# A new opening for a delta-rule attention kernel with two feed-forward layers: zero state, norms, W34 pieces and low parts arranged anew

## What was changed

- Group 0's first half no longer multiplies by the state, which is zero: no `k_state`, no product of q with the state, no subtraction on VectorE, and the state banks are begun by `add_state` itself instead of by identity matmuls over a cleared buffer.
- The norms of k come from the diagonals of the grams after their transposition (a square root on ScalarE), not from squares of k and a sum; the coefficients follow `system_rows`. v of group 0 is scaled on ScalarE by 32 multiplications; later groups are scaled on GpSimd behind its transposed copies.
- Five W34 pieces stand ahead of group 0, and three (24 matmuls) in its slots. The first two run in halves: both use the first half of `wo1`, then both the second.
- The low parts of w1 and w2 are made on GpSimd. GpSimd also copies two blocks of the inverse transposed (`turn_eights`, `turn_sixteen`), and the solve's products and reductions then run over contiguous innermost elements.
- Nine identity matmuls run on TensorE before the first grams; k and q of group 0 come in one transfer for each tile and half of the partitions. Loads stand in another order and several raw weights in other buffers.

```diff
+        FILLS = {(0, 0): 3, (0, 1): 3, (0, 2): 3, (0, 3): 3, (0, 4): 3, (0, 5): 3, (0, 6): 2, (0, 7): 2, (1, 0): 2}
+        FIRST_W34 = KF - 3
+        WARM = 9
+        assert sum(FILLS.values()) == 3 * KF
+
+        def parts(tt, slot):
+
+            if (tt, slot) not in FILLS:
+                return []
+            at = FIRST_W34 * KF + sum(FILLS[s] for s in FILLS if s < (tt, slot))
+            return [divmod(at + i, KF) for i in range(FILLS[tt, slot])]
...
...
-        raw = [wfirst[:, j, :, :] for j in (0, 1, 4, 5, 2, 3, 6, 7)]
+        raw = [three(t[:, g, :]) for t in (uu, ysb) for g in range(NP)]
+        raw += [wfirst[:, j, :, :] for j in range(8)]
         raw += [three(asb[:, :, :].rearrange("p a c -> p (a c)")[:, 0:DM]),
                 three(mfirst.rearrange("p a f t c -> p (a f t c)")[:, KF // 2 * DM:KF // 2 * DM + DM])]
-        raw += [wst[:, j, :, :] for j in range(2)] + [wraw[:, j, :, :] for j in range(4)]
+        raw += [three(msb[:, :, :, :].rearrange("p a b c -> p (a b c)")[:, j * DM:(j + 1) * DM]) for j in range(2)]
...
             def load_w3(f):
                 sp.dma_start(w3s[f], w3t[f]).then_inc(w3_in[f], 16)
 
-            for tt in range(2):
-                sp.dma_start(kqs[0:D, 0, 2 * tt:2 * tt + 2, :, :], kq[0, 0, :, tt]).then_inc(kq_in[0][tt], 16)
+            for tile in range(TPG):
+                sp.dma_start(kqs[0:D, 0, tile:tile + 1, :, :],
+                             kq[0, 0, :, tile // 2, tile % 2:tile % 2 + 1]).then_inc(kq_first[tile], 16)
             load_w3(0)
             sp.dma_start(wos[0], wo1[:, 0:4, :]).then_inc(wo1_in[0], 16)
             load_w3(1)
             load_v(0)
-            for f in range(2, 4):
+            for f in range(2, 5):
                 load_w3(f)
-            for j in range(KF):
+            for j in range(2 * KF):
                 load_w(j)
-            for f in range(4, 6):
-                load_w3(f)
-            for j in range(KF, 2 * KF):
-                load_w(j)
+            load_w3(5)
+            load_k(1)
             for f in range(6, KF):
                 load_w3(f)
-            sp.wait_ge(w34_done, TPG)
-            load_k(1)
+            sp.wait_ge(w34_done, 2)
             load_kq(1, 0)
+            sp.wait_ge(w34_done, 4)
             load_kq(1, 1)
             sp.wait_ge(w34_done, KF)
             load_v(1)
...
-            const(pool.memset(st[:, :, :], 0.0))
...
+            def turn_eights(n):
+                pool.wait_ge(solve, GSOLVE * n + EIGHTS0)
+                pool.sem_inc(pool_passed, 1)
+                pool.tensor_copy(row8(0, [DIAG16, 2], [HB, EB], [1, EB]),
+                                 col8(0, [DIAG16, 2], [1, EB], [HB, EB])).then_inc(rows8, 1)
+
+            def turn_sixteen(n):
+                pool.wait_ge(solve, GSOLVE * n + MERGED8)
+                pool.sem_inc(pool_passed, 1)
+                pool.tensor_copy(amat[:, 0:QB, QB:HB],
+                                 xt[:, QB:HB, QB:HB].rearrange("p j i -> p i j")).then_inc(rows16, 1)
+
+            def low_w(j):
+                pool.wait_ge(w_high, j + 1)
+                pool.sem_inc(pool_passed, 1)
+                pool.tensor_tensor(pieces[j][2], raw[j], pieces[j][1].bitcast(F32), ALU.subtract).then_inc(w_low, 1)
+
             for n in range(NG):
-                scale_v(n)
+                turn_eights(n)
+                turn_sixteen(n)
+                if n == 0:
+                    for j in range(2 * KF):
+                        low_w(j)
+                else:
+                    scale_v(n)
...
 
                 dve.wait_ge(gd_kept, TPG * (n + 1))
                 dve.transpose(amat[:, :, :], gd[:, :, :].rearrange("p s i -> p i s")).then_inc(solve, 1)
+
+            def coefficients(n, par):
+
+                dve.wait_ge(k_norm, n + 1)
+                dve.tensor_scalar(root[:, :], root[:, :], 1e-6, None, ALU.add).then_inc(coef, 1)
+                dve.wait_ge(coef, GCOEF * n + 1)
+                dve.reciprocal(inv[:, :], root[:, :]).then_inc(coef, 1)
+                dve.wait_ge(coef, GCOEF * n + 2)
+                dve.tensor_tensor(cb[:, :], inv[:, :], bet[:, n, :], ALU.mult).then_inc(coef, 1)
+                dve.wait_ge(coef, GCOEF * n + 3)
+                dve.tensor_tensor(ci[:, :], cb[:, :], inv[:, :], ALU.mult).then_inc(solve, 1)
                 if not static_below(n, 1):
                     dve.wait_ge(inverse, n)
-                dve.wait_ge(solve, GSOLVE * n + 1)
+                dve.wait_ge(solve, GSOLVE * n + 2)
                 dve.tensor_copy(steps_of(xt, 0, [HB + 1, HB]), ci[:, :]).then_inc(solve, 1)
-                dve.wait_ge(solve, GSOLVE * n + 2)
                 rows = steps_of(amat, 0, [DIAG8, HB // EB], [HB, EB], [1, EB])
                 dve.tensor_tensor(rows, rows, steps_of(ci, 0, [EB, HB // EB], [1, EB], [0, EB]),
                                   ALU.mult).then_inc(solve, 1)
+                dve.transpose(nrm[:, par, :], root[:, :]).then_inc(coef, 1)
 
             def substitute(n, rows):
 
 
             def eights_products(n):
 
...
                 for b in range(2):
-                    x22 = steps_of(xt, b * DIAG16 + EB * HB + EB, [0, EB], [HB, EB], [1, EB])
-                    dve.tensor_tensor(t[:, b], x22, z8[:, b].unsqueeze(3).to_broadcast([P, EB, EB, EB]),
+                    dve.tensor_tensor(t[:, b], row8(b, [0, EB], [HB, EB], [1, EB]),
+                                      z8[:, b].unsqueeze(2).to_broadcast([P, EB, EB, EB]),
                                       ALU.mult).then_inc(solve, 1)
 
             def eights_sums(n):
 
-                t = tmp[:, 0:2 * EB * EB * EB].rearrange("p (b k j i) -> p b k j i", b=2, k=EB, j=EB)
+                t = tmp[:, 0:2 * EB * EB * EB].rearrange("p (b k i j) -> p b k i j", b=2, k=EB, j=EB)
                 dve.wait_ge(solve, GSOLVE * n + EIGHTS + 2)
                 for b in range(2):
                     dve.tensor_reduce(steps_of(xt, b * DIAG16 + EB, [HB, EB], [1, EB]),
-                                      t[:, b].rearrange("p k j i -> p k i j"), AX_X, ALU.add,
-                                      negate=True).then_inc(solve, 1)
+                                      t[:, b], AX_X, ALU.add, negate=True).then_inc(solve, 1)
 
             def first_products(n, k0, j0, part):
 
...
 
             def right_hand(n, par, tt, g):
                 q = TPG * n + NP * tt + g
-                dve.wait_ge(ks_done, q + 1)
+                dve.wait_ge(ks_done, q + 1 - NP)
                 dve.wait_ge(v_scaled, n + 1)
                 tile = NP * tt + g
                 dve.tensor_tensor(rr[:, g, :], vs[:, par, tile * DM:(tile + 1) * DM], chain[g],
                 dve.wait_ge(cross, q + 1)
                 for bb in range(2):
                     rows = slice(64 * bb + HB, 64 * bb + C)
-                    ins = dve.tensor_tensor(rr[rows, g, :], rr[rows, g, :], chain[g][rows, :], ALU.subtract)
+                    before = vs[rows, 0, g * DM:(g + 1) * DM] if q < NP else rr[rows, g, :]
+                    ins = dve.tensor_tensor(rr[rows, g, :], before, chain[g][rows, :], ALU.subtract)
                 ins.then_inc(rhs2, 1)
-
-            def low_w(first, count):
...
-                elif f % 2 == 0:
-                    for j in range(2):
-                        dve.wait_ge(w34_sent[j], 16 * (KF // 2))
+                elif f == 0:
+                    dve.wait_ge(w_low, 2 * KF)
                 dve.tensor_tensor(msb[:, f // 2 % 2, f % 2, :], asb[:, f % 2, :], bbank[f % 2],
                                   ALU.mult).then_inc(product, 1)
...
-                right_hand(n, par, 0, 0)
-                right_hand(n, par, 0, 1)
+                if n > 0:
+                    right_hand(n, par, 0, 0)
+                    right_hand(n, par, 0, 1)
                 product_of(0, 0)
-                if first:
-                    keep_pt(0, 0, 2, first_gbank[2])
-                weights(0, 4)
-                if ahead:
-                    sum_squares(n + 1)
...
-                    coefficients(n + 1, nxt)
...
-                weights(4, 6)
...
-                weights(10, 6)
...
                 product_of(0, 4)
                 if ahead:
+                    coefficients(n + 1, nxt)
+                if ahead:
                     substitute(n + 1, range(1, EB))
                 product_of(0, 5)
-                if ahead and not first:
+                if ahead:
                     eights_first(n + 1)
                 low_x(n, 0, 0)
                 low_x(n, 0, 1)
...
-                if first:
-                    eights_first(n + 1)
-                    eights_products(n + 1)
...
-            dve.wait_ge(consts, 8)
-            keep_pt(0, 0, 0, first_gbank[0])
+            dve.wait_ge(consts, 7)
+            for tile in range(3):
+                keep_pt(0, 0, tile, first_gbank[tile])
+            system_rows(0)
             dve.wait_ge(beta_in, 16)
-            sum_squares(0)
-            keep_pt(0, 0, 1, first_gbank[1])
             coefficients(0, 0)
```

(160 more changed lines are left out.)

23 lines of the change are left out of this document (8 added, 15 removed).

## The computation

```python
def _attn_ref(q, k, v, beta) -> np.ndarray:
    B, H, S, D = q.shape          # 4, 8, 768, 48
    k_n = k / (np.linalg.norm(k, axis=-1, keepdims=True) + 1e-06)
    state = np.zeros((B, H, D, D), dtype=np.float32)
    for t in range(S):
        kt, vt, bt = (k_n[:, :, t], v[:, :, t], beta[:, :, t, None])
        y[:, :, t] = np.einsum('bhd,bhde->bhe', q[:, :, t], state)
        v_old = np.einsum('bhde,bhd->bhe', state, kt)
        state = state + bt[:, :, :, None] * np.einsum('bhd,bhe->bhde', kt, vt - v_old)

def _moe_ref(x, w1, w2, w3, w_out):        # x: 3072 x 384, d_ff 1024
    a = x @ w1
    b = x @ w2
    h = a * b @ w3
    return (h @ w_out)

def _moe2_ref(x, w_in, w_out, g_ln):
    h = x @ w_in
    e = np.exp(h - np.max(h, axis=-1, keepdims=True))
    solu = h * (e / (np.sum(e, axis=-1, keepdims=True) + 1e-09))
    ln = (solu - mu) / np.sqrt(var + 1e-06) * g_ln      # mu, var over d_ff
    return (ln @ w_out)

# reference(): attention, then _moe_ref, then _moe2_ref on its (B*S, H*D) output
```

## Baseline

| what | value |
|---|---|
| time, median of 3 runs | 813.81 us (811.75 to 815.58) |
| profiled execution | 811.5 us, its span 809.8 us |
| PE busy | 781.1 us (96%) |
| DVE busy | 491.3 us (61%) |
| ACT busy | 349.5 us (43%) |
| POOL busy | 37.4 us (5%) |
| PE busy, 0 to 10, 10 to 20, 20 to 30 us | 2.10, 9.63, 8.84 us |
| PE busy, 50 to 60, 60 to 70, 70 to 80 us | 8.65, 9.55, 8.67 us |
| PE busy, 80 to 90, 90 to 100 us | 8.16, 8.20 us; granted clock 1.00 and 0.66 |
| PE busy, 100 to 120, 120 to 140, 140 to 180 us | 19.30, 20.00, 40.00 us |
| identity matmuls into the state bank (L1416) | at 23.94, 1.55 us for 4 |
| grams of a tile (L1250) | 1.96 us for 32 records |
| strided reductions of the solve of group 0 (L913) | 2.00 and 3.84 us |
| first up products (L1341) | at 94.50 us |
| scalings of v on GpSimd from group 2 on | start every 69.00 us |

### One profiled run, no edit

How to read it: one execution, slowest core, us unless ns; L and a number is a source line. 1 busy time by engine, 2 the same in 40 slices (tenths; PEclk the granted TensorE clock), 3 DMA queues, 4 the chain that set the end, 5 groups by cost and what they waited for, 6 DMA issues and landing times.

```text
span 809.8 us, 22506 instructions
## 1 busy us (share of the span) xinstructions
PE 781.1 (96%) x9708; PEld 708.1 (87%) x9708; DVE 491.3 (61%) x806; ACT 349.5 (43%) x724; POOL 37.4 (5%) x66
## 2 busy tenths in 40 slices
PE   5999899999999999999999999999999999999995
PEld 5557799999999999999999998888799999999994
DVE  1986986696588487759622164443265666656652
ACT  4426335434523633453332344444245444454542
POOL 1100101000100100100000000000010000100000
PEclk9999899999999999999999999999999999999999
DMA  9960342035025004403101447640000000000000
GB/s 285 345 157 2 90 107 79 29 81 145 28 68 157 30 31 109 115 29 113 41 29 42 150 156 208 217 148 1 1 19 22 21 20 22 24 21 19 21 23 26
DMA packets 36552, 65.39 MB, mean 81 GB/s; under 512 B 3184, under 2 KB 25840, under 8 KB 35312
## 3 DMA queue, kind: packets, MB, share of 16 engines
q1 hardware_dynamic: 33888, 58.47, 24.3%
q10 hardware_dynamic: 2576, 5.60, 2.1%
HBM read 45.19 MB, written 18.87 MB: 79 GB/s over the span
## 4 chain that ended last, share of the span: by engine, by line
PE 90%; DVE 4%; DMA 3%; ACT 1%; issue 1%; ACTq 0%; DVEq 0%
PE ps L1341 25%; PE ps L516 12%; PE ps L493 12%; PE ps L480 12%; PE ps L1250 4%; PE ps L1354 4%; PE ps L1274 4%; PE ps L1300 3%; PE ps L1262 3%; PE ps L1302 3%; PE ps L505 2%; DMA mfirst<-in_wo 2%; PE ps L1311 2%; PE ps L1286 2%; PE ps L1325 1%; DMA m_dram<-msb 1%
## 5 line engine op out<-in xcount | busy, mean ns | idle before, releaser
L1156 ACT COPY asb<-ps 128x256 f32<-128x256 f32 x96 | 35.7, 371 | 149.4 <-PE ps L1341 148.7
L965 DVE TENSOR_TENSOR msb<-asb,ps 128x256 f32<-128x256 f32 x96 | 39.9, 416 | 87.0 <-ACT asb L1156 82.5
L516 PE MATMUL ps<-woh,uth 128*128 128x384 f32 x192 | 64.6, 337 | 2.3 <-DVE utl L442 2.3
L516 PE MATMUL ps<-woh,utl 128*128 128x384 f32 x192 | 64.5, 336 | 0.0
L516 PE MATMUL ps<-wol,uth 128*128 128x384 f32 x192 | 64.3, 335 | 0.0
L442 DVE TENSOR_TENSOR utl<-ps,uth 128x512 fp32r<-128x512 f32 x48 | 30.9, 685 | 49.5 <-ACT uth L342 49.5
L1341 PE MATMUL ps<-xh,w1h 128*128 128x256 f32 x288 | 57.4, 308 | 2.0 <-DVE msb L965 2.0
L1250 PE MATMUL ps<-kqs 48*64 48x128 f32 x768 | 48.2, 278 | 11.0 <-DMA kqs<-in_kq 7.9
L328 ACT ACTIVATE e<-ps,stats 128x1024 f32<-128x1024 f32 x24 | 26.8, 1116 | 69.8 <-DVE stats L409 69.8
L480 PE MATMUL ps<-mh,w34h 128*128 128x512 f32 x144 | 56.0, 389 | 0.0
L480 PE MATMUL ps<-ml,w34h 128*128 128x512 f32 x144 | 56.0, 389 | 0.0
(11 more groups left out here) (147 smaller groups left out, 1811.3 us busy)
## 6 DMA issues: line engine op xcount, KB each, us to landing
m_dram<-msb SPq DMA_DIRECT2D x42, 256.0 KB, 2.1
mrest<-m_dram SPq DMA_DIRECT2D x36, 256.0 KB, 5.9
kqs<-in_kq SPq DMA_DIRECT2D x22, 384.0 KB, 6.9
vs<-in_vtok SPq DMA_DIRECT2D x6, 768.0 KB, 10.1
out<-wst SPq DMA_DIRECT2D x24, 192.0 KB
ks<-in_ktok SPq DMA_DIRECT2D x5, 768.0 KB, 4.9
mfirst<-m_dram SPq DMA_DIRECT2D x12, 256.0 KB, 6.0
kqs<-in_w3t SPq DMA_DIRECT2D x4, 512.0 KB, 18.7
```

The costliest lines, as they stand in the source:

```text
L516: ins = pe.matmul(ob, xx[:, j, k, :], w[:, 4 * j + k, :], start=(j == 0 and k == 0 and p == 0), stop=(j == 1 and k == 3 and p == 2))
L965: dve.tensor_tensor(msb[:, f // 2 % 2, f % 2, :], asb[:, f % 2, :], bbank[f % 2], ALU.mult).then_inc(product, 1)
L1156: act.copy(asb[:, f % 2, :], abank[f % 2]).then_inc(a_kept, 1)
```

## A guess before measuring

TensorE, busy almost without a gap from about 100 us, was taken as the bound. First up products 8.2 us earlier plus some 1 us of slow clock: 813.8 less 9 is 805 us, range 800 to 810.

## Measured

Run time went down by 1.7%.

The changed kernel takes 800.63 us (median of 4, 799.97 to 801.32) against 814.68 us (811.75 to 815.58) for the kernel before: 14 us less, ratio 0.9834 with a 95% interval of 0.9806 to 0.9862. Its profiled execution took 801.32 us with a span of 799.2 us.

A forecast was written before the change was run, and what follows sets the result against it.

The forecast's parts named there:

- The work taken off TensorE: Before the first up products: first k_state pair 2.07 us, state-clearing identity products 1.5, half the output products of two tiles about 1.9.
- the wait of 3.64 us: TensorE's wait for group 0's second-half right-hand sides; blamed on 16 VectorE subtractions, most should go with those on GpSimd.
- another danger: GpSimd's 16 subtractions beside the solve of group 0, taking turns with VectorE, cost the solve perhaps 2 us.
- The forecast of the inverse: End of group 0's solve: 47 us from shorter steps, near 49 us with perhaps 2 us lost to GpSimd; before 54.7.
- the gram transposition: Ahead of the solve of group 0: expected 4.5 us earlier.
- the small steps: Steps before the substitution in the solve of group 0: expected 0.5 us shorter.
- the reductions: Reductions in the solve of group 0, read with a stride before the change: expected 3 us off.
- TensorE waits some 6 us for the inverse: In the opening, five W34 pieces end near 43 us, the inverse comes near 49 us, and TensorE waits between.
- the W34 pieces end near 43 us: Ahead of group 0: five W34 pieces of about 5.2 us are left of seven, ending near 43 us.
- the 86.3 us forecast: Start of the first up products: 37.2 us of TensorE work and gaps after the inverse near 49 us, 8.2 us earlier.
- The slow clock: Behind the wait for right-hand sides, granted clock 0.66 for ten microseconds; some 1 us of it should go.
- The forecast saving of 9 us: Whole kernel: first up products 8.2 us earlier plus some 1 us of slow clock, taken from 813.8 us.

## Review

### Why the prediction was right in its range and wrong in its sum

The prediction was faster, 805 us, with a range of 800 to 810; measured were 800.6 us. The direction and the place (the opening) were right: from the first up products to the end the kernel took 715.3 us before and 714.8 us after, about 69 us a group. Of its steps, several were not, and that the time still lies in the range, at its lower end, is in part luck: slips in both directions are in it.

**The main cause is an earlier start of group 0.** Two more of the eight W34 pieces stand behind that start, and the inverse is ready early enough to allow it. With these pieces put back ahead of group 0 the kernel took 810.0 instead of 800.6 us; with the inverse alone made 6.5 us later it took 808.2 us. So each half, undone alone, gives back more than half of the 14 us. What is then left, 4 to 6 us below the kernel before, was not split further. The chain that counts begins at the grams of group 1: their last tile starts at 64.33 instead of 76.57 us, 12.2 us earlier; VectorE then transposes, substitutes, makes the low parts of x and the right-hand sides, and the up products of TensorE can only follow. W34 work depends on none of this and fills TensorE meanwhile. From these last grams to the products with the right-hand sides it is 18.6 us, where it was 15.2, because block products and coefficients now stand ahead of them; so the change itself gave 3.4 of the 12.2 us back. The first up products start at 84.4 instead of 94.5 us.

**The work taken off TensorE, named first among the gains (2.07, 1.5 and about 1.9 us), was nearly worthless here.** With all products on the zero state put back the kernel took 801.3 us, 0.7 us more. The reason given was that TensorE is the bound; it is so behind 100 us, but near 82 us VectorE's chain is. Less work only made TensorE arrive earlier, wait 2.23 us for the right-hand sides and run at half speed behind the wait. Where VectorE made the low parts of x and those right-hand sides before the first block products of the next solve, this wait and the slow clock behind it vanished and the kernel took 798.2 us. That is 3 us below the 801.3 us with the work put back, but no run has the work and the new order of VectorE together, so how much of the 3 us is the removed work stays open.

**That the wait of 3.64 us came from the 16 subtractions of low parts on VectorE was wrong.** With them back on VectorE the changed kernel took 800.9 us: VectorE sits idle for 2.5 to 4.8 us ahead of each mask of the grams of group 1, and they fit in. In the kernel before it had finished them and was idle for 1.80 us when its chain to the right-hand sides began. There the wait came from the order (the right-hand sides behind the substitution) and from GpSimd's product over v, which held one small VectorE product for 2.67 us; with that product delayed in the kernel before the wait was 1.14 us. The prediction had seen this 2.67 us, and used it for another danger only. The time of the kernel before did not fall with its wait (814.6 beside 813.7 us): beside GpSimd's product VectorE's next two block products then took 3.85 instead of 1.28 us, and the clock was low for longer in the trace.

**The forecast of the inverse, near 49 us with 2 us of it from GpSimd, had GpSimd's part mis-sized.** The inverse came at 46.7 us. The other parts came out: the gram transposition 5.3 us earlier (4.5 expected), the small steps 0.5 us shorter (0.5), the reductions 3.1 us shorter (3). The low parts on GpSimd made the solve 0.7 us longer, 30.3 us against 29.6 with them on VectorE, although each took 0.95 us from start to start and not the estimated 0.7. Reductions never got longer (1.22 and 2.29 us with and without GpSimd beside them); products with two inputs in SBUF did, 2.29 to 2.67 us, and GpSimd's own subtractions went from 0.99 to 3.05 us. The Trainium skill, page "SBUF — State Buffer", section "Who interferes with whom", says that a VectorE instruction with two SBUF inputs contends with a GpSimd instruction that reads SBUF, for ports that one engine locks against the other, and that on trn2 a reduction never contends. The traces agree on both: the small product of 2.67 us ended at 87.46 us, as GpSimd's product did (87.42). Short pieces on GpSimd cost a VectorE product at most 0.4 us here, the one long piece before cost it 2.5 us.

**That TensorE waits some 6 us for the inverse did not happen.** The prediction let the W34 pieces end near 43 us and put the inverse next. In the code the three W34 matmuls of slot 0 and the first grams of group 1 stand ahead of that wait. The pieces ended at 45.2 us, 2.2 us later than forecast: the slow clock behind the wait for `wo1` cost 1.6 us and a wait for ScalarE 0.8 us. TensorE came to the inverse at 49.7 us, 3 us after it was ready. From the end of the pieces to the first up products it had 36.5 us of work (about 36.2 forecast), 0.5 us of wait for k and q and 2.2 us for the right-hand sides: 84.4 us. So the 86.3 us forecast had 6 us of wait for the inverse too much, and against that it left out the later end of the pieces and the new wait for the right-hand sides, 2.2 us each.

**The slow clock was taken at 1 us, from one execution.** The granted clock of 0.66 that it read for ten microseconds is about 6.8 us at half speed, 1.8 us of them still in the wait. Over 19 executions the kernel before took 810.9 to 818.9 us with mean granted clocks of 0.994 down to 0.982. Span times mean clock, roughly the time counted at full speed, varies less: it is 801.4 to 805.6 us in all of them, 809.3 x 0.994 = 804.4 us in a short one and 814.7 x 0.985 = 802.5 us in a long one. Most of the spread is how long TensorE stays at half speed. For the profiled execution of the changed kernel the product is 799.2 x 0.993 = 793.6 us, and its clock was 0.993 to 0.996 in four executions. So of the 14 us about 10 are less time at full speed and about 4 are slow clock. Which wait brings the 4 us is not shown: in the kernel before with its wait cut to 1.14 us the clock was no better. In the runs with the pieces put back and with the late inverse more than half of the loss, some 5 us each, is slow clock by the same reckoning. The profiled execution of before (811.5 us) was among its best. The forecast saving of 9 us was worked out on that trace, where the span shrank by 10.6 us, and then subtracted from the median of 813.8; the rest of the miss lies in that step.

**The start itself gave nothing directly.** W34 starts at 16.8 us in both kernels, before behind the grams and now behind a wait of 3.51 us for `wo1`, although the grams end 3.6 us earlier. What they gave was part of the solve's 5.3 us earlier start. What the identity matmuls alone do was not tried, nor were the norms from the diagonals or the reductions over adjacent elements by themselves.

### What to carry to other kernels

Before crediting work taken off the busiest engine, look at the next wait of that engine behind it: if the wait grows by as much, the gain is another engine's to give. In an opening, start the longest dependence chain first and put independent work (here a weight product) behind its start as filler, and check with what instruction the engine really meets the awaited result. Where two engines lock each other out, moving the long instruction of one may only move the victim on the other. A short wait can cost more than its length when TensorE's clock halves behind it, and then several executions, not one trace, give its price.

### What the runs showed of the hardware

- A fall of the clock does not scale with the wait. Behind 3.64 us the half-speed stretch was about 7 us, behind 2.23 us about 3.5 us, behind 1.14 us about 13.6 us, and behind 1.85 us (low parts back on VectorE) there was none, each in one profiled execution. It varies between executions of the same kernel too: mean clocks from 0.982 to 0.994.
- The Trainium skill, page "TensorE: Matmul & The Clock Gate", section "What's actually happening", tells of a gate that lets through either all of the clock's pulses or half of them, by how busy TensorE has been recently; the windows with a granted clock of 0.50 agree with the lower of the two.
- GpSimd subtracts 128x384 elements in 0.95 us, start to start, where a GpSimd product over 128x1536 elements takes 2.77 us and a VectorE subtraction of 128x384 needs 0.47 us from start to start.
- Reductions of VectorE over an innermost run of adjacent elements took 1.22 and 2.29 us for 1024 and 2048 elements a partition, and 2.00 and 3.84 us with the summed elements at a stride of 8.
- A VectorE product over 36 elements a partition took 2.67 us instead of 0.20 while GpSimd's product of 2.77 us ran, and the next two products together took 3.85 instead of 1.28 us when that GpSimd product was delayed into them.
